# Attention output built transposed: values and a block-diagonal state as weights, in place of y rows and transposes

**Profile.** One profiled execution on the slowest core, in us unless ns is written; L12 is line 12 of the kernel. 1 busy time (PEld: TensorE's weight loads), 2 busy tenths in 40 slices (PEclk: granted clock), 3 DMA queues, 4 the chain that ended last, 5 costly groups with the idle time before them and its releaser, 6 DMA issues.

```text
span 1068.4 us, 14722 instructions
## 1 busy us (share of the span) xinstructions
PE 1028.9 (96%) x5237; PEld 857.0 (80%) x5237; DVE 537.7 (50%) x770; ACT 464.3 (43%) x777; POOL 132.4 (12%) x146
## 2 busy tenths in 40 slices
PE   5999999799999999999999999999999999999997
PEld 4988889688887888877888778888888888888885
DVE  8588887366666766667777632222222222222221
ACT  2222222377778777777777622122321211312212
POOL 2221222500000000003544430000000000000000
PEclk9997678699999999999999999999999999999999
DMA  5354453100000000001111100000100000100001
GB/s 158 102 149 127 131 147 97 52 9 1 1 0 1 1 0 0 0 0 30 52 49 48 45 23 1 1 1 1 60 0 0 0 0 0 59 1 1 1 1 60
DMA packets 35339, 37.55 MB, mean 35 GB/s; under 512 B 4064, under 2 KB 26080, under 8 KB 35296
## 3 DMA queue, kind: packets, MB, share of 16 engines
q1 hardware_dynamic: 35296, 36.98, 11.6%
HBM read 32.24 MB, written 4.72 MB: 35 GB/s over the span
## 4 chain that ended last, share of the span: by engine, by line
PE 90%; DVE 5%; issue 2%; ACT 2%; DMA 0%; DVEq 0%; SPq 0%; ACTq 0%
PE banks L851 26%; PE banks L853 26%; PE banks L852 25%; PE banks L784 4%; PE banks L766 2%; PE banks L791 2%; PE banks L801 1%; PE banks L771 1%; PE banks L810 1%; DVE suffix L572 1%; DVE prefix L589 1%; DVE xlo L631 0%; DVE xlo L724 0%; DVE glo L716 0%; ACT sets L468 0%
## 5 line engine op out<-in xcount | busy, mean ns | idle before, releaser
L851 PE MATMUL banks<-xhi,whi 128*128 (+1 forms) x720 | 286.3, 398 | 4.1 <-DVE xlo L724 2.6
L853 PE MATMUL banks<-xhi,wlo 128*128 (+1 forms) x720 | 284.1, 395 | 0.0
L852 PE MATMUL banks<-xlo,whi 128*128 (+1 forms) x720 | 281.9, 392 | 0.0
L851 PE MATMUL banks<-ghi,whi 128*128 128x512 f32 x504 | 200.1, 397 | 7.5 <-DVE glo L716 7.2
L853 PE MATMUL banks<-ghi,wlo 128*128 128x512 f32 x504 | 198.3, 393 | 0.0
L852 PE MATMUL banks<-glo,whi 128*128 128x512 f32 x504 | 196.8, 391 | 0.0
L744 DVE TENSOR_TENSOR prod<-prod,banks 128x512 f32<-128x512 f32 x72 | 49.5, 687 | 291.8 <-PE banks L853 291.8
L851 PEld LDWEIGHTS banks<-xhi,whi 128*128 128x128 f32 x720 | 136.1, 189 | 34.0 <-DVE xlo L724 3.0
L853 PEld LDWEIGHTS banks<-xhi,wlo 128*128 128x128 f32 x720 | 136.0, 189 | 32.5
L852 PEld LDWEIGHTS banks<-xlo,whi 128*128 128x128 f32 x720 | 136.4, 189 | 31.1
L517 ACT ACTIVATE prod<-banks 128x512 f32<-128x512 f32 x72 | 43.2, 600 | 189.4 <-PE banks L853 189.4
(11 more groups left out here) (66 smaller groups left out, 967.1 us busy)
## 6 DMA issues: line engine op xcount, KB each, us to landing
raw<-w_out_dram SPq DMA_DIRECT2D x28, 192.0 KB, 2.4
xb<-f_dram SPq DMA_DIRECT2D x48, 96.0 KB, 2.4
kb<-k_dram SPq DMA_DIRECT2D x48, 96.0 KB, 2.3
qb<-q_dram SPq DMA_DIRECT2D x48, 96.0 KB, 2.2
vb<-v_dram SPq DMA_DIRECT2D x24, 192.0 KB, 2.5
out_dram<-rows_out SPq DMA_DIRECT2D x18, 256.0 KB, 2.1
raw<-w_in_dram SPq DMA_DIRECT2D x16, 192.0 KB, 2.7
raw<-w_gate_dram SPq DMA_DIRECT2D x12, 192.0 KB, 2.5
```

The lines of the kernel that those rows point to most:

```text
L851: pe.matmul(ps, hi, xh, start=first, stop=False)
L852: pe.matmul(ps, hi, xl, start=False, stop=False)
L853: return pe.matmul(ps, lo, xh, start=False, stop=last)
```

**Starting point.**

| what | value |
|---|---|
| three timed runs | 1069.9, 1095.55, 1094.79 us |
| the profiled execution's own time | 1070.32 us |
| its span in the trace | 1068.4 us |
| TensorE busy | 1028.9 us, 96% |
| VectorE busy | 537.7 us, 50% |
| ScalarE busy | 464.3 us, 43% |
| mean granted TensorE clock | 0.962 |
| matmuls | 5237 |

**Reference program.**

```python
B, H, S, D = 4, 8, 768, 48
f = sigmoid(f_logit)
for t in range(S):                      # per batch and head, state is D x D
    state = f[t][:, None] * state + outer(k[t], v[t])
    y[t] = q[t] @ state
x = y.transpose(0, 2, 1, 3).reshape(B * S, H * D)      # 3072 x 384
h = x @ w_in                                           # 384 x 2048
x = (h * tanh(log1p(exp(h)))) @ w_out
out = (sigmoid(x @ w_gate) * (x @ w_val)) @ w_out2     # d_ff 1536
```

**Change tried.** The values and the state become the weights (the operand that TensorE holds), the masked scores and the query the moving operand, so that the product comes out with features on partitions, in one of two PSUM banks (`x_ps`). Features 0 to 95 of each of three column blocks hold a pair of heads; the fourth pair is spread over rows 96 to 127 of the blocks, and the rows of `w_in` are permuted on the host to fit. The values are padded on the host with 48 zero columns between the two heads of a pair (`VW` = 144), so their load grows from 192 to 288 KB a chunk, and the state is copied by ScalarE into a block-diagonal tile `wide`. The sum of state and update is made in PSUM, by a matmul of the identity with the decayed state, instead of on VectorE. The y rows, their copy and the transposes go, and the pipeline is one step shorter. The fallback path (`redo`) is adapted to the layouts.

```diff
-        vb = sb("vb", [P, 3, DM], F32, at)
+        vb = sb("vb", [P, 3, PAIRS, VW], F32, at)
...
-        y_sb = sb("y_sb", [P, DM], F32, at)
+        wide = sb("wide", [P, PAIRS, 2 * D], F32, at)
...
-        y_ps = banks[:, 2:4, 0:PAIRS * D]
-        sums_ps = bank[2][:, 0:DM].rearrange("p (h a e) -> p h a e", h=2, a=PAIRS)
+        x_ps = [bank[2 + i][:, 0:DM].rearrange("p (c t) -> p c t", c=KC) for i in range(2)]
+        sums_ps = bank[6][:, 0:DM].rearrange("p (a h e) -> p h a e", h=2, a=PAIRS)
         ds_ps = bank[4][:, 0:PAIRS * D].rearrange("p (a e) -> p a e", a=PAIRS)
         kt_ps = bank[5][:, :].rearrange("p (a e) -> p a e", a=PAIRS)
-        yt_ps = bank[6][:, 0:DM].rearrange("p (c t) -> p c t", c=KC)
...
-            def y_rows(b, n):
+            def widen(b, n):
+
+                if n == 0:
+                    return
+                g = b * NCH + n
+                act.wait_ge(decay_done, b * (NCH - 1) + n)
+                act.wait_ge(y_done, g)
+                for par in range(2):
+                    rows = slice(par * HALF, (par + 1) * HALF)
+                    act.activation(wide[rows, :, par * D:(par + 1) * D], state[rows, :, :], ACT.Copy).then_inc(wide_done, 1)
+
+            def x_high(b, n):
                 g = b * NCH + n
                 act.wait_ge(y_done, g + 1)
-                wait(act, yt_done, g)
-                act.activation(y_sb[:, :].rearrange("p (h c) -> p h c", h=2), y_ps, ACT.Copy).then_inc(ysb_done, 1)
-
-            def x_high(b, n):
-                g = b * NCH + n
-                act.wait_ge(yt_done, g + 1)
-                act.activation(xhi[:, :, bass.ds(g * C, C)], yt_ps, ACT.Copy).then_inc(xhi_done, 1)
+                act.activation(xhi[:, :, bass.ds(g * C, C)], x_ps[n % 2], ACT.Copy).then_inc(xhi_done, 1)
 
             def attention(b, n):
-                for lag, do in ((0, gates), (1, keep_total), (4, x_high), (2, k_rows), (3, y_rows)):
+                for lag, do in ((0, gates), (2, widen), (3, x_high), (0, keep_total), (2, k_rows)):
                     if at := lag_a(b, n, lag):
                         do(*at)
 
             act.wait_ge(zeroed, ZEROED)
-            run_a(act, 5, 4, attention)
+            run_a(act, 4, 3, attention)
...
-            def carry(b, n):
-
-                if n == NCH - 1:
-                    return
-                dve.wait_ge(ds_done, b * (NCH - 1) + n + 1)
-                if n == 0:
-                    dve.tensor_copy(state[:, :, :], ds_ps).then_inc(state_done, 1)
-                else:
-                    dve.tensor_tensor(state[:, :, :], state[:, :, :], ds_ps, ALU.add).then_inc(state_done, 1)
-
             def decay(b, n):
 
                 if n == 0:
                     return
                 g = b * NCH + n
                 dve.wait_ge(total_done, g + 1)
-                dve.wait_ge(state_done, b * (NCH - 1) + n)
-                dve.tensor_tensor(state[:, :, :], state[:, :, :], total(g).unsqueeze(2).to_broadcast([P, PAIRS, D]), ALU.mult).then_inc(decay_done, 1)
+                dve.wait_ge(ds_done, b * (NCH - 1) + n)
+                wait(dve, wide_done, 2 * (b * (NCH - 1) + n - 1))
+                dve.tensor_tensor(state[:, :, :], ds_ps, total(g).unsqueeze(2).to_broadcast([P, PAIRS, D]), ALU.mult).then_inc(decay_done, 1)
 
             def x_low(b, n):
                 g = b * NCH + n
                 dve.wait_ge(xhi_done, g + 1)
                 cols = bass.ds(g * C, C)
-                dve.tensor_tensor(xlo[:, :, cols], yt_ps, xhi[:, :, cols].bitcast(F32), ALU.subtract).then_inc(xlo_done, 1)
+                dve.tensor_tensor(xlo[:, :, cols], x_ps[n % 2], xhi[:, :, cols].bitcast(F32), ALU.subtract).then_inc(xlo_done, 1)
...
-                for lag, do in ((0, suffixes), (3, carry), (2, decay), (4, x_low), (0, k_decayed), (0, prefixes), (0, q_decayed), (1, mask)):
+                for lag, do in ((2, decay), (0, suffixes), (0, k_decayed), (3, x_low), (0, prefixes), (0, q_decayed), (1, mask)):
                     if at := lag_a(b, n, lag):
                         do(*at)
 
-            run_a(dve, 4, 4, attention)
+            run_a(dve, 4, 3, attention)
...
             def values(b, n):
 
                 g = b * NCH + n
-                wait(pe, ysb_done, g)
+                x, v = x_ps[n % 2], vb[:, n % 3]
+                wait(pe, xlo_done, g - 1)
                 pe.wait_ge(probs_done, g + 1)
                 pe.wait_ge(v_in[n % 3], (b * (NCH // 3) + n // 3 + 1) * 16)
 
-                for a in range(PAIRS):
-                    for par in range(2):
-                        hd = 2 * a + par
-                        mm = pe.matmul(y_ps[:, par, a * D:(a + 1) * D], probs[:, n % 2, par * PAIRS + a, :], vb[:, n % 3, hd * D:(hd + 1) * D],
-                                       start=a == 0, stop=n == 0 and a == PAIRS - 1, skip_group_check=True)
+                for par in range(2):
+                    last_a = PAIRS - 1
+                    rest = probs[:, n % 2, par * PAIRS + last_a, :]
+                    for c in range(KC):
+                        mm = pe.matmul(x[0:2 * D, c, :], v[:, c, par * D:(par + 2) * D], probs[:, n % 2, par * PAIRS + c, :],
+                                       start=par == 0 and c == 0, stop=par == 1 and n == 0, skip_group_check=True)
+                        if par <= c <= par + 1:
+                            mm = pe.matmul(x[2 * D:P, c, :], v[:, last_a, par * D + 32 * c:par * D + 32 * c + 32], rest,
+                                           start=par == 0 and c == 0, stop=(par == 1 or c == 0) and n == 0, skip_group_check=True)
                 if n > 0:
-                    pe.wait_ge(decay_done, b * (NCH - 1) + n)
-                    for a in range(PAIRS):
-                        for par in range(2):
-                            hd, rows = 2 * a + par, slice(par * HALF, par * HALF + D)
-                            mm = pe.matmul(y_ps[:, par, a * D:(a + 1) * D], qb[rows, n % NCH, a, :], state[rows, a, :],
-                                           start=False, stop=a == PAIRS - 1, skip_group_check=True)
+                    pe.wait_ge(wide_done, 2 * (b * (NCH - 1) + n))
+                    for c in range(KC):
+                        pe.matmul(x[0:2 * D, c, :], wide[:, c, :], qb[:, n % NCH, c, :], start=False, stop=True, skip_group_check=True)
+                        mm = pe.matmul(x[2 * D:P, c, :], wide[:, PAIRS - 1, 32 * c:32 * c + 32], qb[:, n % NCH, PAIRS - 1, :],
+                                       start=False, stop=True, skip_group_check=True)
                 mm.then_inc(y_done, 1)
                 if n == NCH - 1:
                     return
+                wait(pe, decay_done, b * (NCH - 1) + n)
+                if n > 0:
+                    pe.matmul(ds_ps, ident[:, :], state[:, :, :], start=True, stop=False, skip_group_check=True)
                 pe.wait_ge(ktsb_done, b * (NCH - 1) + n + 1)
-                wait(pe, state_done, b * (NCH - 1) + n)
                 for a in range(PAIRS):
                     for par in range(2):
-                        hd, rows = 2 * a + par, slice(par * HALF, (par + 1) * HALF)
-                        mm = pe.matmul(ds_ps[rows, a, :], kt_sb[:, n % 2, a, rows], vb[:, n % 3, hd * D:(hd + 1) * D], start=True, stop=True)
+                        rows = slice(par * HALF, (par + 1) * HALF)
+                        mm = pe.matmul(ds_ps[rows, a, :], kt_sb[:, n % 2, a, rows], v[:, a, 2 * D * par:2 * D * par + D],
+                                       start=n == 0 and a == 0, stop=True, skip_group_check=True)
                 mm.then_inc(ds_done, 1)
-
-            def features(b, n):
-
-                g = b * NCH + n
-                pe.wait_ge(ysb_done, g + 1)
-                wait(pe, xlo_done, g)
-                for c in range(KC):
-                    mm = pe.transpose(yt_ps[:, c, :], y_sb[:, c * P:(c + 1) * P], ident[:, :])
-                mm.then_inc(yt_done, 1)
 
             def attention(b, n):
                 if isinstance(b, int) and (b, n) == (B, 1):
                     guard_row()
-                for lag, do in ((1, scores), (3, features), (2, values)):
+                for lag, do in ((1, scores), (2, values)):
...
+    v_heads = inputs["v"].transpose(0, 2, 1, 3).reshape(B, S, PAIRS, 2, D)
+    v_rows = np.zeros((B, S, PAIRS, VW), np.float32)
+    v_rows[..., 0:D], v_rows[..., 2 * D:] = v_heads[..., 0, :], v_heads[..., 1, :]
+    rest = KC * 2 * D
+    order = np.concatenate([np.r_[c * 2 * D:(c + 1) * 2 * D, rest + 32 * c:rest + 32 * (c + 1)] for c in range(KC)])
+
     arrays = {
         "q": by_chunk(inputs["q"]),
         "k": by_chunk(inputs["k"]),
         "f": by_chunk(inputs["f_logit"]),
-        "v": np.ascontiguousarray(inputs["v"].transpose(0, 2, 1, 3)).reshape(B * NCH, C, DM),
-        "w_in": np.ascontiguousarray(inputs["moe_w_in"].reshape(PAIRS, 2, D, FF1).transpose(1, 0, 2, 3)).reshape(DM, FF1),
+        "v": v_rows.reshape(B * NCH, C, PAIRS, VW),
```

(45 more changed lines are left out.)

**After the run.** The edit cost 4.1% of the run time.

The kernel after took 1109.67 us (median of 10 runs, 1103.37 to 1116.48), against 1083.77 us for the kernel before in the same comparison (10 runs, 1064.77 to 1095.55): a ratio of 1.0408, 95% interval 1.0347 to 1.047. The ratio goes by the fast runs alone, which of the kernel before are the three at 1064.77, 1066.65 and 1069.9 us; the medians give 1.024. It is slower: each of the ten runs after lies above each of the ten before. The range of the prediction, 1042 to 1091 us, missed it.

A forecast was written before the change was run, and what follows sets the result against it. TensorE was taken to bound the attention stage, VectorE close behind. All 24 chunks slow: 24 x 1.3 = 31 us off 1095, giving 1064; half slow: 20 off 1070, giving 1050; it took 1062 us, range 1042 to 1091.

The forecast's parts named there:

- the sum: TensorE's work per attention chunk: 5.80 us of instructions removed, 4.4 us added, so 1.3 us less a chunk.
- the narrow matmuls overlap the wide ones: TensorE, attention stage: matmuls with 32 weight columns hide behind wide ones, leaving 18 x 0.21 + 0.64 = 4.4 us a chunk.
- rival without overlap: All 32 new TensorE instructions in series, 6.8 us plus 0.64 for the identity: 1.7 us more a chunk.
- The way to the other side: No overlap on TensorE in attention: 24 x 1.7 = 41 us added at low clock, about 1136 us; slower by over 2%, 0.15.
- the share of slow chunks: Attention chunks at the low clock: all 24 slow gives 1064 us, half of them slow gives 1050.
- TensorE's wait for `xlo`: Attention stage: the transposes' wait for VectorE's xlo, once 1.28 us, goes as x has two banks.

**Why the prediction was wrong.**

The prediction was 1062 us, faster by over 2% with a chance of 0.58; the kernel took 1109.67 us, a ratio of 1.0408 to the kernel before.

**The main cause: ScalarE's new list puts the copy of transposed k last.** It stands behind the copy of the state into the block-diagonal tile, which waits for the decayed state and through it for TensorE's own state update. The PSUM bank of transposed k comes free late, and TensorE waits for it in 19 chunks, in 16 of them for 1.2 to 2.1 us, 26.2 us in all. With that one copy moved to the front of the list, and nothing else changed, the kernel took 1068.73 us, 41 us less, which is back inside the spread of the kernel before (1061.06 to 1103.98 us in that comparison). Over the attention stage TensorE's idle time fell from 29.8 to 3.5 us. The prediction never spoke of ScalarE's order and so put this wait at nothing. It counted the instructions that came and went, and not what the new copy waits for.

**The clock added to the idle time.** In the kernel after, the granted clock over the stage was 0.92, a mixture of the full level, 2.4 GHz, and the lower one, 1.2 GHz; in the kernel with the copy moved it was 1.00, and as many matmul records took 182.5 us instead of 199.2. The same shows once more where the matmuls were also grouped by width: from 12 to 198 us the clock was 0.90 with the waits in, against 1.00 over the stage with the copy moved too. TensorE's timeline of the kernel after, behind two of the waits:

```profile
81.35 0.76 PE L770 MATMUL banks<-ident,kb 128*128 128x128 f32 x4 [1.59 <-ACT kt_sb L419]
81.91 0.63 PE L785 MATMUL banks<-probs,vb 128*96 128x128 f32 x2
...
92.88 0.66 PE L770 MATMUL banks<-ident,kb 128*128 128x128 f32 x4 [1.70 <-ACT kt_sb L419]
93.37 0.38 PE L785 MATMUL banks<-probs,vb 128*96 128x128 f32 x2
```

Behind the first, the same two wide instructions take 0.63 us that take 0.38 behind the second, though the second wait is the longer. Of the 16 long waits, four have slow matmuls right behind them. So the clock came back when all of them went, but no single one of them tells when it falls. The Trainium skill, "TensorE: Matmul & The Clock Gate", section "Part 1: The HAM clock gate", says that the throttled state is the default and activity releases it; by that rule removing idle time should also give back clock, and these two traces agree, 0.92 against 1.00. The kernel before does not fit it so simply: between 20 and 60 us its TensorE was never idle, and its instructions took the times of the lower level.

**The step that failed in the sum: that the narrow matmuls overlap the wide ones.** The prediction read an overlap from the old state update, whose 16 instructions took 0.064 us each at the slow level. It took the matmuls with 32 weight columns as hidden behind those with 96, and so counted 18 instructions of 0.21 us and 0.64 us for the identity, 4.4 us a chunk in place of 5.8. That inference was not sound. The old instructions have 64 weight columns and 48 moving ones, and no row shows what one costs alone, so their short time does not prove that they overlap, still less that the new shapes would. In the trace the matmuls with 32 weight columns run one after another with those of 96. Without the narrow ones the kernel took 1045.77 us, 64 us less. Of this, 37 us are the 145 narrow matmuls themselves, by the distance to the kernel that has them in a row, and that is their full price of 0.25 us each. At the slow level the replaced stretch takes 123.21 - 113.00 = 10.2 us in the kernel after (chain of waits, below), where the forecast was 4.4 and its rival without overlap had 7.4. The identity alone took 0.94 us of it, priced at 0.64.

```profile
113.00 0.43 PE banks L785 x2
113.43 0.56 PE banks L788 x2
...
122.27 0.94 PE banks L801 x2
123.21 1.03 PE banks L806 x16
```

**A cost that neither side of the prediction had: changing the weight width.** With the same matmuls grouped by width the kernel took 1082.74 us, 27 us less than interleaved. A wide-narrow pair fell from 0.72 to 0.48 us. The Trainium skill, "TensorEngine Tiling (Array Packing)", section "Key Properties", says that tiles can work in parallel but that a change of tiling mode drains TensorE. The second half agrees with the 0.12 us per change here, if the two widths are different modes. The first half, read as parallel work of a wide and a narrow matmul, is not what this trace shows.

**The way to the other side was named too narrowly.** The prediction priced missing overlap at 41 us, to 1136 us, and gave a loss of over 2% a chance of 0.15. The direction came true, but for only part of that reason. The actual loss has three parts: matmuls in series, changes of width, and the wait for the copy. The clock moved against them: its mean over the stage rose from 0.82 to 0.92, where the prediction took the share of slow chunks as given. It also started from 1095 us, the median of three runs; over ten runs the kernel before had a median of 1083.77.

**What held:** TensorE sets the pace of the stage, and VectorE stands close behind. TensorE's wait for `xlo` is gone, as forecast. With both defects removed, the copy first and the matmuls grouped, the kernel took 1041.94 us, 2.5% below the two lowest runs of the kernel before (mean 1069 us), and VectorE was busy 36.0 of 40 us. The idea gains, then, but not by less TensorE work. At the full level the new work takes 4.4 us a chunk where the old took 3.2, and a whole chunk takes 6.8 us where the old one took 98.72 - 92.59 = 6.1 us, a wait of 0.94 us included. The gain goes with the clock: the window before had TensorE busy 175.1 us at a clock of 0.82; this one has it busy 151.2 us at 1.00. The larger v load (288 instead of 192 KB) shows no wait on TensorE in the traces.

**What to carry to other kernels.**

When a change puts a new operation into an in-order engine's list, look at what that operation waits for, and then at everything behind it in the list: a copy whose input was ready 8.6 us earlier (111.88 - 103.3) held up the busiest engine here. Price a matmul by a row of the same shape, weights and moving columns, in series, and assume overlap between matmuls only where a trace shows two of those very shapes overlapping. If matmuls of two weight widths must both run, put each width in a row.

**What the runs showed of the hardware.**

- A float32 matmul with 128 moving columns took 0.23 to 0.25 us at the full clock whether it had 96 or 32 weight columns.
- Each change between the two widths cost about 0.12 us on average. At the full clock, in the interleaved kernel, the weight load of a wide one behind a narrow one came after 0.20 us in which the loader stood idle; that of a narrow one behind a wide one shows no such gap.
- One moved copy was worth 26 us of TensorE's idle time and 17 us of its busy time, the latter with the clock.
- Busy time alone did not tell the clock. Between 20 and 60 us TensorE was busy 40.00 of 40 us both in the kernel before and in the kernel with the k copy first. Its 16 score instructions took 2.08 us in the first and 1.16 us in the second (first line and second line below). The granted clock on record for that stretch is 1.00 in both, so instruction times are the better witness early in these traces, and the 0.82 of the kernel before is too high. What in the new matmuls brings the full clock wasn't tried.

```profile
33.56 2.08 PE L766 MATMUL banks<-qb,kb 48*128 48x128 f32 x16
...
32.33 1.16 PE L765 MATMUL banks<-qb,kb 48*128 48x128 f32 x16
```
